# Block sums of v made by TensorE, and each value product cut into 96 and 24 rows

### What does this kernel compute?

```python
# q, k, v: (2, 8, 768, 64) f32; block 32, window 16
k_sum = k.reshape(B, H, nb, block, D).max(axis=3)
v_sum = v.reshape(B, H, nb, block, D).mean(axis=3)
scores_l = where(|i - j| < 16, scale * q @ k.T, -1e9)
scores_s = scale * q @ k_sum.T + log(block)
a = softmax(concat([scores_l, scores_s], -1))
x = a @ concat([v, v_sum], axis=2)        # -> rows (1536, 512)
# router: each row goes to one of 8 experts (512 -> 1024 -> 512), top 1
x = gate * (relu(x @ w1[e]) @ w2[e])
h = relu(x @ w_in); out = (h * h) @ w_out # 512 -> 2048 -> 512
```

### What was edited?

TensorE makes the sums of a pair from its value tile: for each of 12 sub-blocks a matmul with a 0/1 matrix `pick` of 96 x 24 accumulates into 24 rows of PSUM, and VectorE (for the last pair ScalarE) copies the result to column 0 of the value tile alone. Each value product is then two matmuls that accumulate, one of 96 rows and one of 24 rows. The loads of `v_blk`, the summing, the table in memory and the spreading go. GpSimd regroups k and q of pairs 2 to 7, where ScalarE and VectorE did pairs 2, 3 and half of 4. Fewer warming turns run at the start.

```diff
@@ sync (DMA issue)
-            sp.dma_start(v_blk[:, 0, :], v_blocks[:, 0, :]).then_inc(vb_loaded[0], 16)
...
-            sp.wait_ge(mean_made, 1)
-            load_means(0, 0)
...
-            sp.wait_ge(means_stored[0], 16)
-            sp.wait_ge(means_stored[1], 16)
-            load_means(1, 0)
@@ gpsimd
-            sum_chunk(1)
+            regroup(2)
+            regroup(3)
...
-            spread(2)
-            spread(3)
-            sum_chunk(2)
-            for pair in range(4, PAIRS - 1):
-                regroup(pair + 1)
-                spread(pair)
-            spread(PAIRS - 1)
+            for pair in range(4, PAIRS):
+                regroup(pair)
@@ tensor
+            def sums(it, par):
+                pair = 2 * it + par
+                slot = v_slot(it, par)
+                pe.wait_ge(pick_made, 1)
+                pe.wait_ge(v_loaded[slot], 48 * (it // 2 + 1))
+                for i in range(SUBS):
+                    at = NSUM - 2 - 2 * i
+                    mm = pe.matmul(ps_sum, pick[0:SUM0, at:at + NSUM], v_win[slot][0:SUM0, :, i, 0:D],
+                                   start=(i == 0), stop=(i == SUBS - 1))
+                mm.then_inc(means_summed, 1)
...
-                            mm = pe.matmul(ps_out[QS * s:QS * s + QS, t, hh, 0:D + 1],
-                                           prob_t[:, hh, t * P + QS * s:t * P + QS * s + QS],
-                                           v_win[v_slot(it, par)][:, hh, i, 0:D + 1],
-                                           start=True, stop=True)
+                            for rows, col in ((slice(0, SUM0), i), (slice(SUM0, COLS), 0)):
+                                mm = pe.matmul(ps_out[QS * s:QS * s + QS, t, hh, 0:D + 1],
+                                               prob_t[rows, hh, t * P + QS * s:t * P + QS * s + QS],
+                                               v_win[v_slot(it, par)][rows, hh, col, 0:D + 1],
+                                               start=rows.start == 0, stop=rows.start > 0)
...
@@ tensor, pair_step
                 if pair > 0:
                     wait_turned(pair)
+                sums(*nxt)
                 turn_probs(it, par, 1)
@@ tensor, start
-            keep_warm(psum[:, 4, :], 8)
+            sums(0, 0)
             fill(0, 1, 1)
-            keep_warm(psum[:, 4, :], 6)
+            keep_warm(psum[:, 4, :], 4)
             fill(0, 1, 2)
-            keep_warm(psum[:, 4, :], 4)
@@ vector
+            def move_sums(it, par):
+                pair = 2 * it + par
+                dve.wait_ge(means_summed, pair + 1)
+                dve.tensor_copy(v_win[v_slot(it, par)][SUM0:COLS, :, 0, 0:D], ps_sum).then_inc(means_moved, 1)
...
-            sum_blocks()
             row_max(0, 0, 0)
             row_max(0, 0, 1)
+            move_sums(0, 0)
```

More of the change, by code:

```diff
@@ L84, in build @@
         y_dram = nc.dram_tensor("y_rows", [N + HB * P, DM], F32).ap()
-        mean_dram = nc.dram_tensor("mean_rows", [B * H * NSUM, D], F32).ap()
         ident = sb("ident", [P, P])
@@ L111, in build @@
         wa_lo = sb("wa_lo", [P, PIECES * PIECE], F32R)
-        first = ExitStack()
-        v_blk = sb("v_blk", [P, 3, BLOCK * D], scope=first)
-        first.close()
         w_raw = sb("w_raw", [P, 2 * PIECES, PIECE])
@@ L137, in build @@
         x_all = sb("x_all", [P, B, TILES, DM], scope=one)
-        v_mean = sb("v_mean", [P, 3, D], scope=one)
+        pick = sb("pick", [P, 2 * NSUM - 2], scope=one)
+        sb("filler0", [P, 3 * D - (2 * NSUM - 2)], scope=one)
         emb_sb = sb("emb_sb", [E, DM], scope=one)
@@ L213, in build @@
         ps_qk = psum[:, 7, :]
+        ps_sum = psum[SUM0:COLS, 5, GT * P:GT * P + 2 * D].rearrange("p (h d) -> p h d", h=2)
         ps_emb = psum[:, 6, 0:KC * E]
@@ L252, in build @@
         band_made = sem("band_made")
-        half_summed = sem("half_summed")
         tau_loaded = sem("tau_loaded")
@@ L261, in build @@
         v_loaded = [sem(f"v_loaded{i}") for i in range(4)]
[L262 to L266, removed]
+        pick_made = sem("pick_made")
+        means_summed = sem("means_summed")
+        means_moved = sem("means_moved")
         emb_loaded = sem("emb_loaded")
@@ L350, in build @@
         v_heads = v.rearrange("b h (i r) d -> r (b h i) d", r=QS)
-        v_blocks = v.rearrange("b h (n t) d -> (b h n) (t d)", t=BLOCK).rearrange("(c p) x -> p c x", p=P)
-        mean_heads = mean_dram.rearrange("(h n) d -> n h d", n=NSUM)
         w1_view = w1.rearrange("e (k p) (c f) -> e c p k f", p=P, c=PIECES)
@@ L412, in _ @@
             load_near(0, 0)
-            sp.dma_start(tau_sb[:, 0:1], tau.broadcast_to([P, 1])).then_inc(tau_loaded, 16)
-            sp.wait_ge(mean_made, 1)
-            load_means(0, 0)
             load_qk(2)
-            sp.dma_start(v_blk[:, 1, :], v_blocks[:, 1, :]).then_inc(vb_loaded[1], 16)
             sp.wait_ge(zeros_made, 2)
             load_near(0, 1)
-            load_means(0, 1)
-            sp.dma_start(mean_dram[0:P, :], v_mean[:, 0, :]).then_inc(means_stored[0], 16)
+            sp.dma_start(tau_sb[:, 0:1], tau.broadcast_to([P, 1])).then_inc(tau_loaded, 16)
             load_qk(3)
@@ L425, in _ @@
             load_qk(4)
-            sp.wait_ge(means_stored[0], 16)
-            sp.wait_ge(means_stored[1], 16)
-            load_means(1, 0)
             load_near(1, 1)
[L430 to L439, removed]
+            for pair in range(5, PAIRS):
+                load_qk(pair)
+                load_near((pair - 1) // 2, (pair - 1) % 2)
+            load_near(PAIRS // 2 - 1, 1)
             def store_x(b):
@@ L541, in _ @@
             pool.memset(mask[:, 1, GT, NEAR - PAD:NEAR], NEG).then_inc(consts_made, 1)
-            pool.wait_ge(vb_loaded[0], 16)
             pool.wait_ge(consts_made, 1)
[L545 to L554, removed]
+            after(pool.memset(pick[:, :], 0.0))
+            cols = pick[0:SUM0, NSUM - 2:NSUM]
+            after(pool.memset(cols, 1.0))
+            after(pool.affine_select(out=cols, in_=cols, compare_op=ALU.is_ge, fill=0.0, base=-PAD,
+                                     pattern=[[-BLOCK, 2]], channel_multiplier=1))
+            pool.affine_select(out=cols, in_=cols, compare_op=ALU.is_ge, fill=0.0, base=PAD + BLOCK - 1,
+                               pattern=[[BLOCK, 2]], channel_multiplier=-1).then_inc(pick_made, 1)
+            pool.wait_ge(pick_made, 1)
             for i in range(2, 4):
@@ L586, in split_win, with regroup @@
                     .then_inc(win_split, 1)
[L589 to L597, removed]
-            sum_chunk(1)
+            def regroup(pair):
+                for dst, src, loaded, done in ((k_side, k_raw, k_loaded, k_regrouped),
+                                               (q_side, q_raw, q_loaded, q_regrouped)):
+                    pool.wait_ge(qk_filled, 3 * pair - 3)
+                    end_waits()
+                    pool.wait_ge(loaded[pair % RAWS], 16 * (pair // RAWS + 1))
+                    pool.tensor_copy(dst[pair % 2][:, :, :, :].rearrange("p j h d -> p h j d"),
+                                     src[pair % RAWS][:, :, :, :]).then_inc(done[pair % 2], 1)
+                    pool.wait_ge(done[pair % 2], pair // 2 + 1)
+                    end_waits()
+            regroup(2)
+            regroup(3)
             pool.memset(ones[:, :], 1.0)
@@ L683, in scatter @@
                     scatter_rows(idx_s, b + 1)
-            pool.wait_ge(means_spread, PAIRS - 2)
             end_waits()
@@ L782, in scores @@
                 mm.then_inc(scored, 1)
+            def sums(it, par):
[8 more added lines that the diff above has]
+                mm.then_inc(means_summed, 1)
             def turn_probs(it, par, g):
                 n = 2 * (2 * it + par) + g
+                if g == 0:
+                    pe.wait_ge(means_moved, 2 * it + par + 1)
                 pe.wait_ge(exped, n + 1)
@@ L801, in values @@
                     slot = v_slot(it, par)
-                    pe.wait_ge(v_loaded[slot], 48 * (it // 2 + 1) + 32 * (slot < 2))
-                    if it > 0:
-                        pe.wait_ge(means_spread, 2 * it + par - 1)
+                    pe.wait_ge(v_loaded[slot], 48 * (it // 2 + 1))
+                    pe.wait_ge(means_moved, 2 * it + par + 1)
                 if not (isinstance(n, int) and n == 0):
@@ L932, in _ @@
             wait_turned(5)
+            sums(3, 0)
             turn_probs(2, 1, 1)
@@ L946, in _ @@
             wait_turned(6)
+            sums(3, 1)
             turn_probs(3, 0, 1)
@@ L1190, in move_prob @@
                 act.copy(prob_t[:, hh, :], ps_prob[0:COLS, hh, 0:GT * P]).then_inc(prob_moved[hh], 1)
+            def move_sums(it, par):
+                pair = 2 * it + par
+                act.wait_ge(means_summed, pair + 1)
+                act.copy(v_win[v_slot(it, par)][SUM0:COLS, :, 0, 0:D], ps_sum).then_inc(means_moved, 1)
             def move_pair(pair, bank=4, half=0):
@@ L1202, in pair_step @@
                 if fills:
```

(24 more changed lines are left out.)

### What did one profiled run look like?

One profiled execution on the slowest core, in us unless ns is written; L12 is line 12 of the kernel. 1 busy time (PEld: TensorE's weight loads), 2 busy tenths in 40 slices (PEclk: granted clock), 3 DMA queues, 4 the chain that ended last, 5 costly groups with the idle time before them and its releaser, 6 DMA issues.

```text
span 538.8 us, 9633 instructions
## 1 busy us (share of the span) xinstructions
PE 514.5 (95%) x3895; PEld 441.9 (82%) x3895; DVE 268.0 (50%) x438; ACT 233.0 (43%) x411; POOL 92.8 (17%) x129
## 2 busy tenths in 40 slices
PE   5887987799999999999999999999999999999997
PEld 5776867788998989999888888888888888888885
DVE  7765867858575866647662222243222234222222
ACT  5766646755666664545552222142222233222221
POOL 5547321212543022251010000000000000000000
PEclk9989999999999999999999999999999999999999
DMA  7899834797779858678400000130000012000002
GB/s 225 211 222 222 197 129 157 243 384 252 257 241 361 293 158 288 204 292 275 165 30 0 1 0 1 36 120 0 1 1 2 0 40 78 1 0 1 0 1 78
DMA packets 57826, 69.61 MB, mean 129 GB/s; under 512 B 22288, under 2 KB 40720, under 8 KB 57400
## 3 DMA queue, kind: packets, MB, share of 16 engines
q1 hardware_dynamic: 54328, 57.41, 34.5%
q0 software_dynamic: 3456, 11.60, 6.2%
HBM read 58.65 MB, written 10.06 MB: 128 GB/s over the span
## 4 chain that ended last, share of the span: by engine, by line
PE 84%; DMA 6%; DVE 3%; POOL 3%; SPq 1%; issue 1%; ACT 1%; POOLq 0%; DVEq 0%
PE psum L971 25%; PE psum L972 25%; PE psum L973 25%; DMA v_blk<-in_v 4%; POOL v_blk L593 2%; PE psum L812 1%; PE psum L965 1%; PE psum L750 1%; PE psum L1075 1%; DMA mean_rows<-v_mean 1%; DMA x_rows_sb<-x_rows,gather_tab 1%; PE psum L884 1%; DVE wa_lo L1713 1%; POOL v_blk L548 1%; PE psum L792 1%
## 5 line engine op out<-in xcount | busy, mean ns | idle before, releaser
L1821 DVE TENSOR_TENSOR h_sq<-h_relu 128x512 f32<-128x512 f32 x48 | 33.2, 692 | 140.2 <-ACT h_relu L1373 140.2
L1373 ACT ACTIVATE h_relu<-psum 128x512 f32<-128x512 f32 x48 | 28.7, 598 | 145.8 <-PE psum L973 145.8
L971 PE MATMUL psum<-wb_hi,h_hi 128*128 128x512 f32 x208 | 82.5, 397 | 0.1
L973 PE MATMUL psum<-wb_hi,h_lo 128*128 128x512 f32 x208 | 81.1, 390 | 0.0
L972 PE MATMUL psum<-wb_lo,h_hi 128*128 128x512 f32 x208 | 81.0, 389 | 0.0
L971 PE MATMUL psum<-x_hi,win_hi 128*128 128x512 f32 x192 | 74.9, 390 | 0.0
L973 PE MATMUL psum<-x_hi,win_lo 128*128 128x512 f32 x192 | 74.7, 389 | 0.0
L972 PE MATMUL psum<-x_lo,win_hi 128*128 128x512 f32 x192 | 74.7, 389 | 0.0
L971 PE MATMUL psum<-x_hi,wa_hi 128*128 128x256 f32 x224 | 63.8, 285 | 0.2 <-DVE x_lo L1724 0.2
L973 PE MATMUL psum<-x_hi,wa_lo 128*128 128x256 f32 x224 | 63.4, 283 | 0.0
L972 PE MATMUL psum<-x_lo,wa_hi 128*128 128x256 f32 x224 | 63.4, 283 | 0.0
(11 more groups left out here) (214 smaller groups left out, 868.4 us busy)
## 6 DMA issues: line engine op xcount, KB each, us to landing
w_raw<-in_moe_w SPq DMA_DIRECT2D x56, 512.0 KB, 5.9
win_raw<-in_moe_w_in POOLq DMA_DIRECT2D x8, 512.0 KB, 7.6
w_raw<-in_moe_w_out SPq DMA_DIRECT2D x8, 512.0 KB, 5.2
k_raw<-in_k SPq DMA_DIRECT2D x8, 384.0 KB, 4.2
q_raw<-in_q SPq DMA_DIRECT2D x8, 384.0 KB, 4.7
v_blk<-in_v SPq DMA_DIRECT2D x3, 1024.0 KB, 6.4
v_win<-in_v SPq DMA_DIRECT2D x8, 384.0 KB, 5.5
x_rows<-x_all SPq DMA_DIRECT2D x2, 1536.0 KB, 9.1
```

Of the source, the lines that this page charges most:

```text
L971: pe.matmul(o, l_hi, r_hi, start=start, stop=False)
L973: return pe.matmul(o, l_lo, r_hi, start=False, stop=stop)
L1373: act.activation(h_relu[f % 2][:, :], ps_h2[:, f % 2, :], ACT.Relu).then_inc(relu_made, 1)
L1821: dve.tensor_tensor(h_sq[f % 2][:, :], h_relu[f % 2][:, :], h_relu[f % 2][:, :], ALU.mult)\
```

### How long did it take before?

| what | before |
|---|---|
| median of the runs | 541.18 us |
| the profiled execution | 540.59 us, span 538.8 us |
| TensorE matmuls (PE) | 514.5 us busy, 95% of the span |
| VectorE (DVE) / ScalarE (ACT) / GpSimd (POOL) | 268.0 / 233.0 / 92.8 us busy |
| moved by DMA | 69.61 MB |

### Faster or slower?

New time over old: 1.296, so slower.

The kernel with the change took 701.78 us, the median of four runs (698.32 to 705.17), against 540.4 us before (median of four runs, 539.57 to 544.9): a ratio of 1.296 (95% interval 1.287 to 1.306). The profiled execution took 702.52 us with a span of 700.6 us; TensorE's matmuls are busy for 690.2 us of it.

A forecast was written before the change was run, and what follows sets the result against it. TensorE nearly always limits the attention. Up to the router's logits, sums 18 plus halves 11.5 less 11 given back make 18.5 us; later 9.5 us, about 5 hidden; a clock gain would return 2 us: 562 us (547 to 578).

The forecast's parts named there:

- a cut half pair: Value products of a half pair, cut into 96 and 24 rows: 48 instructions, 2.0 us taken, 1.15 us more than before.
- The forecast's way to the other side: Narrow pieces and sums share TensorE like the score tiles, cost almost nothing: 531 us; faster by over 1% had chance 0.05.
- 2 us from a granted clock of 1.00: TensorE from 45 to 60 us: a granted clock of 1.00 in place of 0.89 would return 2 us.
- The sums: On TensorE, 12 matmuls of 128 columns, 24 instructions at 135 ns each: about 3 us per pair.
- less would be given back: Attention's gaps from 18 to 68 us return 7 us at most, plus about 4 us before the first pair: 11 us.

### Why was the prediction wrong?

The forecast was 562 us (547 to 578), slower; the kernel took 701.78 us. The direction was right, the size far off.

**The main cause.** The change makes TensorE alternate, matmul by matmul, between two shapes, 96 rows and 24. At the full clock each such matmul (two instructions) takes about 0.25 us: four instructions in 0.50 us where the clock was 1.00. When all have one shape, one takes 0.07 us (0.85 us for 12, with the two sub-blocks of a tile side by side in two column halves). A half pair of values went from 0.85 us to between 6.8 and 9.8 us, and there are sixteen. The instructions of the value products were busy for 139.5 us in place of 15.8 us. With the products in one piece and the rest of the change kept the kernel took 556.29 us, so the cut makes about 145 of the 161 us. That it is the order shows in a variant whose 24-row results go to another bank of PSUM: alternating it took 702.51 us, and with the same instructions sorted so that equal shapes stand together 564.23 us. The change itself, only reordered to 96, 96, 24, 24, took 606.06 us.

**The step that failed.** The forecast put a cut half pair at 2.0 us, between 1.7 us if the pieces overlap and 2.55 us if both pieces of a product follow one another. It multiplied steps that had been seen in a row of equal shapes, and gave no price to changing the shape. For equal shapes the bounds were nearly right: 48 instructions of 120 rows took 1.60 us, and that kernel took 559.54 us. With 4 changes of shape a half pair took 1.98 us, the forecast's own figure, and the kernel 564.23 us, 2 us from the forecast. With 12 changes it took 3.16 us, with 24 about 6.1 us at the full clock (an estimate from steps of 0.25 and 0.26 us). From 0 to 12 that is 0.13 us for each change ((3.16 - 1.60) / 12), from 12 to 24 it is 0.25 us. The order of the change also leaves just one column half between two changes, so that the two halves may no longer work side by side; that this makes the second 12 dearer is argued, no run separates it.

The Trainium skill states in "TensorEngine Tiling (Array Packing)", Key Properties: "Mode switching requires drain". The runs agree in so far as each change of shape costs time, 0.10 to 0.13 us up to 12 changes. The modes listed there have rows of 128, 64 and 32; that 24 rows fall into another mode than 96 or 120 is this document's reading of the list. The runs don't tell whether draining alone makes up the 0.13 us or weight loads that can no longer run ahead are part of it.

**The rivals.** The forecast's way to the other side was that narrow pieces share TensorE as the score tiles do and cost almost nothing, 531 us. The score tiles do: they alternate between rows 0 to 63 and 64 to 127, and four of those products take 0.20 us at the full clock. But they are all 64 rows high; the number of rows, which is what changes here from piece to piece, stays the same.

Or the two pieces of a product could have waited for each other in PSUM. With the 24-row results sent to another bank the kernel was just as slow, 702.51 us, at the same 0.41 us a step of the lower clock. Gotcha 1 on the same page of the Trainium skill says that different row tiles cannot access one bank at the same time; no run here shows that as a cost.

**The clock.** The forecast hoped for 2 us from a granted clock of 1.00 from 45 to 60 us, where the kernel before had 0.89. The clock went the other way: 0.50 in that stretch, in which the trace lists TensorE as busy for 15.00 of 15 us. At 0.50 the step of two instructions rises from about 0.25 to 0.41 us, and six turns of 128 columns from 0.80 to 1.47 us. Sixteen halves at 6.1 us would be 98 us; they took 139.5 us, so by this estimate about 41 us of the loss on the products comes with the clock. The clock also slows all that stands between the products: the other matmuls, 3689 in either kernel, were busy 28.7 us longer than with the products in one piece (550.7 and 522.0 us). So nearly half of the 145 us, some 70 us, came with the lower clock, a cost that the forecast did not have. The clock followed the order of the matmuls: with one shape, or with the shapes grouped, it stayed at 1.00 from 30 to 90 us, and in the order 96, 96, 24, 24 it was 0.78 from 90 to 120 us.

"TensorE: Matmul & The Clock Gate" in the Trainium skill gives the half rate to an idle engine (Part 1, the two states). Here a TensorE that the trace lists as busy throughout was held at it. As the trace models the ends of matmuls, it can't show whether the array itself stood idle inside those 0.25 us; why the clock fell stays open.

**What held.** The sums were put at about 3 us per pair and took 2.75 us at the full clock (up to 5.25 us at the lower one). That less would be given back than the sums cost was right as well: with the products in one piece TensorE stood idle for 17.5 us in place of 24.3, 6.8 us less where the forecast had up to 11, while the sums kept it busy for 22.7 us. GpSimd's busy time fell from 92.8 to 76.5 us in the kernel with the change, VectorE's stayed (268.0 and 267.6 us). With the products in one piece the kernel was still 2.35% slower than before (1.96 to 2.74).

### What carries over to other kernels?

Cutting a contraction into row pieces of different sizes is not priced by rows and columns alone: count how often the shape changes in the stream of matmuls, and order the stream so that equal shapes stand together (here 138 us by order alone, clock included). Price a new pattern from a place in the trace that has that pattern, not from a run of equal instructions. When all matmuls of a stretch slow down by the same factor, look at the granted clock of that stretch before looking for waits.

### What did the runs show of the hardware that was not expected?

A TensorE that the trace lists as busy without a gap was granted half its clock: 0.50 from 45 to 60 us, with 116 instructions in 15 us. The drop came with matmuls that alternated in shape and ended behind them; from 300 us on, with long runs of equal matmuls, the clock was 1.00.

A matmul of 24 rows cost as much as one of 120: 12 instructions of either took 0.49 and 0.50 us when grouped, and two of either 0.25 and 0.26 us when alternating at the full clock. What cost time was the change between them: the same 48 instructions of a half pair took 1.98 us with 4 changes and about 6.1 us with 24.
